# A windowed attention pipeline: weighing one step later, emptying one step earlier, values loaded behind keys and queries

**Trace summary.** One profiled execution on the slowest core, in us unless ns is written; L12 is line 12 of the kernel. 1 busy time (PEld: TensorE's weight loads), 2 busy tenths in 40 slices (PEclk: granted clock), 3 DMA queues, 4 the chain that ended last, 5 costly groups with the idle time before them and its releaser, 6 DMA issues.

```text
span 641.7 us, 8950 instructions
## 1 busy us (share of the span) xinstructions
PE 580.9 (91%) x3551; PEld 490.6 (76%) x3551; DVE 299.3 (47%) x618; ACT 202.3 (32%) x457; POOL 196.3 (31%) x193
## 2 busy tenths in 40 slices
PE   5576656669999999999899999999999999999998
PEld 2454545558888888899898988888888888888886
DVE  4666566597755744459877941113211122211112
ACT  4456565455332522232423533332110112111110
POOL 7366667574324332206320545440000000000000
PEclk8879899989999999999899999999999999999999
DMA  7997000012110000203100233320100000100001
GB/s 157 272 230 214 2 2 2 2 55 93 57 59 1 2 0 2 83 10 121 34 1 1 73 125 99 99 66 1 66 1 0 1 0 1 66 0 1 0 1 65
DMA packets 10297, 33.11 MB, mean 52 GB/s; under 512 B 1408, under 2 KB 1792, under 8 KB 10240
## 3 DMA queue, kind: packets, MB, share of 16 engines
q1 hardware_dynamic: 10256, 32.54, 18.0%
HBM read 29.39 MB, written 3.15 MB: 51 GB/s over the span
## 4 chain that ended last, share of the span: by engine, by line
PE 77%; DVE 10%; ACT 6%; issue 3%; DMA 2%; SPq 1%; POOL 0%; POOLq 0%; DVEq 0%
PE banks L966 75%; ACT e_sb L558 3%; DVE x L760 2%; DMA q_in<-qT 1%; DVE e_sb L717 1%; ACT x_t L567 1%; DVE x L756 1%; ACT x_hi L564 1%; PE banks L1048 1%; DVE bn L870 1%; DMA stage_mlp<-w 1%; DVE fold_lo L831 1%; PE banks L1121 1%; SPq L395 1%; DVE x_lo L824 1%
## 5 line engine op out<-in xcount | busy, mean ns | idle before, releaser
L949 DVE SCALAR_TENSOR_TENSOR h_lo<-banks,h_hi 128x512 fp32r<-128x512 f32 x48 | 33.2, 692 | 199.8 <-ACT h_hi L690 199.8
L690 ACT ACTIVATE h_hi<-banks 128x512 fp32r<-128x512 f32 x48 | 28.7, 598 | 212.1 <-PE banks L966 212.1
L966 PE MATMUL banks<-w_hi,h_hi 128*128 128x512 f32 x192 | 75.7, 394 | 0.0
L966 PE MATMUL banks<-un_hi,w_hi 128*128 128x512 f32 x192 | 75.2, 392 | 0.4 <-DVE un_lo L901 0.4
L966 PE MATMUL banks<-un_lo,w_hi 128*128 128x512 f32 x192 | 75.0, 391 | 0.0
L966 PE MATMUL banks<-w_lo,h_hi 128*128 128x512 f32 x192 | 74.9, 390 | 0.0
L966 PE MATMUL banks<-un_hi,w_lo 128*128 128x512 f32 x192 | 74.8, 390 | 0.0
L966 PE MATMUL banks<-w_hi,h_lo 128*128 128x512 f32 x192 | 74.8, 390 | 0.0
L558 ACT ACTIVATE e_sb<-e_sb,negmax 128x260 f32<-128x260 f32 (+1 forms) x96 | 46.6, 486 | 51.6 <-DVE negmax L717 51.5
L303 POOL TENSOR_TENSOR w_lo<-stage_mlp,w_hi 128x512 fp32r<-128x512 f32 x32 | 41.1, 1310 | 61.3 <-ACT w_hi L289 61.3
L717 DVE CUSTOM_DVE_ANT_0 e_sb<-banks,mask 128x260 f32<-128x260 f32 (+1 forms) x96 | 35.0, 403 | 42.4 <-PE banks L966 42.4
(11 more groups left out here) (134 smaller groups left out, 1226.8 us busy)
## 6 DMA issues: line engine op xcount, KB each, us to landing
stage_mlp<-w SPq DMA_DIRECT2D x16, 512.0 KB, 3.5
v_sb<-v SPq DMA_DIRECT2D x8, 576.0 KB, 21.0
stage<-w_tok SPq DMA_DIRECT2D x6, 768.0 KB, 4.2
out<-u SPq DMA_DIRECT2D x12, 256.0 KB, 2.1
k_in<-kT SPq DMA_DIRECT2D x14, 198.0 KB, 16.6
q_in<-qT SPq DMA_DIRECT2D x14, 192.0 KB, 18.4
stage<-dft_s SPq DMA_DIRECT2D x3, 768.0 KB, 4.4
stage<-w_theta SPq DMA_DIRECT2D x2, 512.0 KB, 12.7
```

The source lines that it names most:

```text
L690: nc.scalar.activation(h_hi[:, g % 3], bank[UP_BANK[g % 3]][:], ACT.Relu).then_inc(hhi_done, 1)
L949: nc.vector.scalar_tensor_tensor(out=h_lo[:, g % 3], in0=bank[UP_BANK[g % 3]][:], scalar=0.0, in1=h_hi[:, g % 3].bitcast(F32), op0=ALU.max ...
L966: return pe.matmul(o, lhsT, rhs, start=start, stop=stop, skip_group_check=True)
```

**Starting point.**

| | before |
|---|---|
| median of 3 runs | 645.95 us (644.71 to 651.19) |
| the profiled execution, its own time | 643.43 us |
| its span in the profile | 641.7 us |
| TensorE busy over the span | 91% |
| VectorE, ScalarE, GpSimd busy | 47%, 32%, 31% |
| TensorE clock over the span, share of full | 0.976 |

**Task.**

```python
scores = scale * np.matmul(q, k.transpose(0, 1, 3, 2))
keep = is_sink | in_window
scores = np.where(keep, scores, -1000000000.0)
scores = scores - np.max(scores, axis=-1, keepdims=True)
a = np.exp(scores)
a = a / (np.sum(a, axis=-1, keepdims=True) + 1e-09)
return np.matmul(a, v).astype(np.float32)
...
theta = x @ w_theta
zr, zi = x * np.cos(theta), x * np.sin(theta)
y = einsum('ts,bsd->btd', w_tok_r, zr) + einsum('ts,bsd->btd', w_tok_i, zi)
u = x + y
x = u + np.maximum(u @ w_ch, 0.0)
...
u = x + np.real(np.fft.fft(np.fft.fft(x, axis=1), axis=2))
un = (u - mu) / np.sqrt(var + 1e-06)
return u + np.maximum(un @ w_ch1, 0.0) @ w_ch2
```

**Change tried.** TensorE weighs a duo five steps after its scores instead of four. ScalarE empties a duo's result in its step `d + 4` instead of `d + 5`. VectorE masks the second unit of a step before it inverts the sums of the duo before. GpSimd makes `x_lo` before it normalises instead of behind. The weights of the angles are split in steps 9 to 11 instead of 4 to 6. ScalarE's own DMA queue issues the four loads of the first pair's queries, and each pair's values are issued behind the keys and queries of the pair after it. The order of some end-of-loop pieces moves with these.

```diff
-        LAG_TURN, LAG_PV = 3, 4
+        LAG_TURN, LAG_PV = 3, 5
+        LAG_ROUND_X = 4
...
+            def load_v(n):
+                b, p = n // NPAIR, n % NPAIR
+                sp.dma_start(v_sb[b][:, p], v[b, p]).then_inc(v_in[n], 16)
...
-                        sp.dma_start(q_in[rows, n, t0 * P:t1 * P],
-                                     qT[b, p][rows, a, t0 * P:t1 * P]).then_inc(done, 16)
-                if n == 0:
-                    sp.dma_start(eye_f[:], eye).then_inc(eye_in, 16)
-                sp.dma_start(v_sb[b][:, p], v[b, p]).then_inc(v_in[n], 16)
+                        if n:
+                            sp.dma_start(q_in[rows, n, t0 * P:t1 * P],
+                                         qT[b, p][rows, a, t0 * P:t1 * P]).then_inc(done, 16)
 
             load_pair(0)
+            sp.dma_start(eye_f[:], eye).then_inc(eye_in, 16)
+            load_pair(1)
+            load_v(0)
             if n_sink:
                 sp.wait_ge(sink_zero, 1)
                 sp.dma_start(v_sink[0:4 * n_sk], v_sinks).then_inc(sink_in, 16)
-            load_pair(1)
+            load_pair(2)
+            load_v(1)
             load_chunk(0)
             load_chunk(1)
-            for n in range(2, PAIRS):
+            for n in range(3, PAIRS):
                 load_pair(n)
+                load_v(n - 1)
+            load_v(PAIRS - 1)
...
# GpSimd
             for sl in range(DUOS + LAG_PV + 1):
+                if sl > LAG_PV:
+                    rest_x(sl - LAG_PV - 1)
                 if 1 <= sl <= DUOS:
                     normalise_duo(sl - 1)
-                if sl == DUOS + 1:
+                if sl == DUOS:
                     whole_x(0)
-                if sl > LAG_PV:
-                    rest_x(sl - LAG_PV - 1)
...
# ScalarE
+            for t0, t1, done in ((0, FIRST, qk_first), (FIRST, NS, qk_in[0])):
+                for a in range(2):
+                    rows = slice(a * DH, (a + 1) * DH)
+                    act.dma_start(q_in[rows, 0, t0 * P:t1 * P], qT[0, 0][rows, a, t0 * P:t1 * P]).then_inc(done, 16)
...
-                if sl in (4, 5):
-                    split_hi(act, first["theta"] + sl - 4)
-                if sl == DUOS + LAG_PV:
+                if sl in (9, 10):
+                    split_hi(act, first["theta"] + sl - 9)
+                if sl == DUOS + LAG_TURN:
                     act.wait_ge(normed, DUOS)
                     whole_turns(0)
-                if sl > LAG_PV:
-                    round_x(sl - LAG_PV - 1)
+                if 0 <= sl - LAG_ROUND_X < DUOS:
+                    round_x(sl - LAG_ROUND_X)
...
# VectorE
                 if 0 <= sl - LAG_TURN < DUOS:
                     unpack(sl - LAG_TURN)
+                if sl < DUOS:
+                    mask_max(2 * sl + 1)
                 if 1 <= sl <= DUOS:
                     invert(sl - 1)
-                if sl in (5, 6):
-                    split_lo(dve, first["theta"] + sl - 5)
-                if sl < DUOS:
-                    mask_max(2 * sl + 1)
+                if sl in (10, 11):
+                    split_lo(dve, first["theta"] + sl - 10)
```

**Predicted.** The prediction took the attention steps to be bounded by a closed loop through TensorE, VectorE and ScalarE's emptying copy. It summed 645.95 - 21 (steps) - 3 (start) + 1.5 (end) = 623.5 us, predicting 624 us, range 616 to 634.

**Effect.** Faster: a run takes 6.5% less time than it did.

The kernel after the change takes 604.1 us (median of four runs, 603.15 to 605.81); the kernel before took 645.33 us in the same comparison (641.96 to 651.19). The ratio is 0.9355, with a 95% interval of 0.9283 to 0.9427. The change saves 41 us; the predicted 624 us and its whole range, 616 to 634 us, lie above the measured time.

A forecast was written before the change was run, and what follows sets the result against it.

The forecast's parts named there:

- where the time was: Attention steps: no engine full, 4.59 us a step, a closed loop in which TensorE waits for ScalarE's 0.28 us emptying copy.
- the size of the open step: Attention, 21 steps: each falls from 4.58 to 3.6 us, above GpSimd's 2.95, giving back 21 x 1.0 = 21 us.
- the start: Program start: TensorE waits until 18.5 us for the second pair's queries; earlier loads take off about 3 us.
- the end: Behind the last attention scores: the longer lag adds one weighing, 1.5 us.
- The rival: Attention: emptying waits for later weighing, closing a new 4.5 us loop; only the start gains, about 644 us; within 1% 0.05.

**Why the prediction named the right cause and too small a gain.**

**The main cause.** The kernel before ran its attention steps, each of which handles one duo (two query tiles of a pair of heads), in a closed loop: TensorE weighed into a result bank and made scores, VectorE masked them, ScalarE took the exponentials and behind them emptied the bank, and TensorE's next weighing waited for that copy. There are two result banks: the weighing of duo d, in step d + 4, needed the bank of duo d - 2, which ScalarE emptied in its step d + 3, only one step back and behind that step's exponentials. With the weighing in step d + 5 that emptying lies two steps back, and the loop is open. The kernel before with only that distance changed (weighing five steps behind the scores, emptying five steps behind) takes 610.7 us against 649.4 us on the same chip; the kernel after with the old distances (four and five steps, and GpSimd's order that goes with them) takes 644.8 us against 604.1. In the traces the 21 steps from the fourth to the last scores fall from 96.3 to 61.6 us, 34.7 of the 40.3 us by which the span is shorter.

**Right: where the time was.** The prediction said that no engine was full in these steps, that each step waited for the emptying copy, and that the change opens this loop. TensorE's waits for that copy, 19 of them with 32.0 us in all, are gone.

**Wrong: the size of the open step.** This is the step of the prediction that failed. It took the busiest engine's 2.95 us and added 0.65 us for handshakes, "I estimate 3.6 us", with no row behind the 0.65, and so counted 21 x 1.0 = 21 us. The step measures 2.93 us, the gain 34.7 us. The trace shows why nothing is to be added: TensorE's waits are 3.8 us in all over the 21 steps, 1.5 of them for VectorE's masking, and GpSimd and VectorE are each 97% busy, so the handshakes fall beside work on other duos and not behind it. Two runs tell which engine's work sets the step: 8.4 us of useless copies on ScalarE left the time as it was (603.1 us against 604.1), and 5.3 us of the same on VectorE made it 607.9 us, 3.8 us more than the kernel after and 4.8 us more than the one with the copies on ScalarE. GpSimd is as full as VectorE, and its share was not tried. With the measured steps in the prediction's own sum (645.95 - 34.7 - 3 + 1.5) the result is 609.8 us; this term is 13.7 of the 19.4 us between the predicted 623.5 and the measured 604.1.

**Left out: the clock.** In the kernel before TensorE's granted clock was 0.93 of full over the 21 steps, in the kernel after 1.00. Where the clock was full before, from 83.42 to 96.70 us, three steps took 13.28 us, 4.43 us each, and not 4.58. So up to 21 x 0.15 = 3 us of the 34.7 are the slower clock. This is an estimate from the traces; a split of weights of 0.93 us also stands in the chain in the slow stretch, and no run separates the two.

**Too small: the start.** The prediction gave about 3 us to the earlier arrival of the second pair. TensorE starts its fourth step, the first that needs that pair, 7.6 us earlier in the two traces, and with all loads put back the time is 610.0 us, 5.9 us more. (This start varies: with the old loads it lay at 18.50, 17.61 and 16.35 us in three kernels' traces, with the new at 10.75 to 11.55 us in six.) The last queries of the second pair are issued at 5.74 us and not at 9.24, 3.5 us earlier, which is about what the prediction counted. They also take only 5.1 us from issue to use and not 9.3, and that part was not counted. Which of the two edits, values behind or ScalarE's queue for the first queries, brings how much was not tried. The Trainium skill, "DMA: Bandwidth & Descriptors", section "Issuing engines are not separate DMA queues", says that loads issued from several engines run on the same 16 DMA engines and that only issue time is saved. The traces agree with the saved issue time: an issue takes 0.6 us, and four of them left the queue in front of the second pair. The other two that no longer stand in front of it are the first values and the sinks' values, 0.43 us each to issue.

**About right: the end.** One weighing more behind the last scores was put at 1.5 us; the stretch from there to the angles of the second token tile is 2.1 us longer.

**The rival did not come.** The prediction's worst case was a new loop in which the emptying waits for a weighing that TensorE issues late. ScalarE does wait there, 9 times with 2.9 us in all, but it has that time to spare. That the time is spare is shown by the copies added to ScalarE, which cost nothing. The prediction also counted on the emptying one step earlier and on VectorE masking before it inverts. Neither was needed: with the emptying alone put back to five steps the time is 602.3 us, with VectorE's order alone put back 605.9 us.

**What to carry to other kernels.**

In a software pipeline over several engines, look for the engine whose last instruction of a step releases the first instruction of the next step elsewhere; if that is a buffer being emptied, one step more before it is filled again can open the loop without any work taken away (here 610.7 us from 649.4 us by two shifted loop indices). In this kernel the opened step cost the busiest engine's own time, 2.93 us, with nothing to add for handshakes. What bounds the new step is found by adding a small useless operation to one engine at a time: where it costs nothing there is room. The busy share alone would not have told: over the 21 steps ScalarE stood at 90% busy and took 8.4 us of copies for nothing, while VectorE stood at 97% and 5.3 us of copies cost 3.8 to 4.8 us.

**What the runs showed of the hardware.**

**The closed loop's times scatter with the clock.** The kernels with the closed loop vary far more from run to run than the others, and roughly with their mean granted clock: the kernel before took 640.7 us at 0.981 and 654.16 us at 0.955, and the kernel after with the old distances 637.43 us at 0.987 and 649.0 us at 0.96. All runs of the open kernels have clocks of 0.980 to 0.994, and none of them is more than 3.5 us from the fastest of its kernel. Among these the clock hardly shows: the kernel before with only the weighing moved took 610.66 us at 0.980 and 610.9 us at 0.994.

**Where the clock fell.** In the kernel before it was 0.50 of full, its lower level (1.2 of 2.4 GHz), from 16 to 22 us: in the last part of TensorE's longest idle time, 6.33 us before the fourth step, and in 3.5 us of work behind it. It was 0.50 again from 33 to 39 us, after an idle time of 2.8 us, and from 74 to 77 us, after one of 1.8 us. Other idle times of 1.8 us brought no fall: before the weighing at 83.42 us TensorE also stood still for 1.8 us, and from 78 to 138 us the clock stayed at 1.00. The Trainium skill, "TensorE: Matmul & The Clock Gate", section "What's actually happening", says that "the default state is throttled, and activity releases the throttle". The traces agree in part: over the 21 steps the clock was 0.93 with TensorE busy 62.3 of 96.3 us and 1.00 with 57.7 of 61.6 us, but in the kernel before it was also 1.00 from 42 to 60 us with TensorE busy only 11.2 of the 18 us.

**Three engines near full at once.** Over 61.63 us GpSimd was busy 59.89, VectorE 59.80 and TensorE 57.66 us, with semaphores between all of them in every step. Engines that each work through their own order of instructions, with this many handshakes, came within 3% of the busiest one's work. TensorE's figure rests on modelled ends of its matmuls.
